# The next block's norm one pair later in two halves, the gated product split by token halves, and two output tiles held back in the last pair

### Which function is being tuned?

```python
def _moe_ref(x, w_in, w_out, alpha):            # 2304 x 512, d_ff 2048
    h = x @ w_in
    g = np.maximum(h, 0.0) + alpha * np.minimum(h, 0.0)
    return g @ w_out

def _moe2_ref(x, w_gate, w_val, w_out, rms_g):  # 2304 x 512, d_ff 1536
    rms = np.sqrt(np.mean(x * x, axis=-1, keepdims=True) + 1e-06)
    xn = x / rms * rms_g
    g = xn @ w_gate
    silu = g * (1.0 / (1.0 + np.exp(-g)))
    val = xn @ w_val
    return silu * val @ w_out

def reference(...):
    attn_out = _attn_ref(q, k, v)               # 4 x 8 x 576 x 64
    x = attn_out.transpose(0, 2, 1, 3).reshape(B * S, H * D)
    x = _moe_ref(x, ...)
    return _moe2_ref(x, ...)
```

### What does the change do?

- The next block's squares move from pair 0 to pair 1, in two halves with a wait of their own; the sum's split, the matmul and the root move from pair 1 to 2, the reciprocal's halves into pair 3, the scaling into pair 4. The load of the next block's `xn` is released by the sixth low part of the tokens and the token sums, not by the seventh.
- The gated product is split into `g2` by token halves (`h`), not by hidden chunks; tiles 3, 4, 5 are formed before 0, 1, 2.
- In the last pair VectorE adds output tiles 4 and 5 of the pair before only in `pair_end`, and splits `wo` ahead of product 2.
- In the first MLP's last half the pieces of block 0's norm sit in other chunks, and stand ahead of `chunk_lo`; the two weight splits are in chunks 10 and 12.

```diff
-    SQ0, SUM0, MS0, ROOT0, RINV0, SCALE0 = 1, 4, 5, 6, (7, 8), (9, 9, 10, 11)
-    WHI0, WLO0 = (8, 9), 12
+    SQ0, SUM0, MS0, ROOT0, RINV0, SCALE0 = 1, 4, 6, 6, (7, 8), (9, 9, 11, 11)
+    WHI0, WLO0 = (8, 9), (10, 12)
+        def y_tile(q):
+            return (q + YT // 2) % YT
# SyncE, load of the next block
-                    sp.wait_ge(s_tlo, NS * i)
+                    sp.wait_ge(s_tc, 8 * i)
+                    sp.wait_ge(s_tlo, NS * (i - 1) + 6)
# GpSimd
-                if i + 1 < NB2 and p == 0:
+                if i + 1 < NB2 and p == 1:
                     square_sums(i + 1)
# ScalarE
-            def norm(i):
+            def norm(i, j):
                 act.wait_ge(s_x2_in, 16 * i + 16)
-                for j in range(2):
-                    act.activation(tf[:, 2 * j:2 * j + 2, :], xn[:, 2 * j:2 * j + 2, :], ACT.Square).then_inc(s_sq, 1)
+                if i > 0:
+                    act.wait_ge(s_tlo, NS * i)
+                act.activation(tf[:, 2 * j:2 * j + 2, :], xn[:, 2 * j:2 * j + 2, :], ACT.Square).then_inc(s_sq, 1)
-            def g_hi(n, c):
-                act.wait_ge(s_g2, 4 * n + 3 + c)
+            def g_hi(n, h):
+                own = slice(h * TH, (h + 1) * TH)
+                act.wait_ge(s_g2, 4 * n + 4 - h)
                 if n > 0:
-                    act.wait_ge(s_y, YT * n)
-                act.activation(g2[:, c, 0, :], g2f[:, c, :], ACT.Copy).then_inc(s_g2hi, 1)
+                    act.wait_ge(s_y, YT * n - (YT // 2 if h else 0))
+                act.activation(g2[:, :, 0, own], g2f[:, :, own], ACT.Copy).then_inc(s_g2hi, 1)
             def pair_end(n):
+                g_hi(n, 1)
                 silu_of(n, 2)
                 g_hi(n, 0)
-                g_hi(n, 1)
             def pair(n):
-                if p == 1 and i + 1 < NB2:
-                    norm_hi(i + 1)
                 snapshot(n, 0, 0, 0)
                 snapshot(n, 0, 0, 1)
                 silu_of(n, 0)
+                if p == 1 and i + 1 < NB2:
+                    norm(i + 1, 0)
+                if p == 2 and i + 1 < NB2:
+                    norm_hi(i + 1)
...
-                if p == 1 and i + 1 < NB2:
+                if p == 2 and i + 1 < NB2:
                     norm_root(i + 1)
                 silu_of(n, 3)
                 out_hi(n)
-                if p == 0 and i + 1 < NB2:
-                    norm(i + 1)
+                if p == 1 and i + 1 < NB2:
+                    norm(i + 1, 1)
# VectorE
             def pair_end(n):
                 combine(n, 2)
+                g_lo(n, 1)
+                if n + 1 == NP:
+                    y_sum(n - 1, 4)
                 product(n, 3)
+                if n + 1 == NP:
+                    y_sum(n - 1, 5)
                 g_lo(n, 0)
-                g_lo(n, 1)
             def pair(n):
-                if p == 1 and next_block:
-                    norm_lo(i + 1)
                 combine(n, 0)
                 product(n, 0)
+                if p == 0 and i > 0:
+                    token_lo(i, 5)
+                if p == 2 and next_block:
+                    norm_lo(i + 1)
...
-                if p in (2, 3) and next_block:
-                    norm_inverse(i + 1, p - 2)
+                if p == 3 and next_block:
+                    norm_inverse(i + 1, 0)
                 if p == 4 and next_block:
-                    norm_scale(i + 1, 2)
-                    norm_scale(i + 1, 3)
+                    norm_scale(i + 1, 0)
+                    norm_scale(i + 1, 1)
...
-                y_sums(4, 5)
+                if more:
+                    y_sums(4, 5)
                 if p == 3 and next_block:
-                    norm_scale(i + 1, 0)
-                    norm_scale(i + 1, 1)
+                    norm_inverse(i + 1, 1)
+                if p == 4 and next_block:
+                    norm_scale(i + 1, 2)
+                    norm_scale(i + 1, 3)
...
+                if not more:
+                    out_lo(n)
                 product(n, 2)
-                out_lo(n)
+                if more:
+                    out_lo(n)
             def first_mlp(b, half, group, last=False):
...
                     run_steps(group, 2 * c + 1)
-                    chunk_lo(b, half, c)
                     if last:
...
-                        if c == WLO0:
-                            weight_lo(0, 0)
-                            weight_lo(0, 1)
-                        for j in TOPS0.get(c, ()):
+                        if c in WLO0:
+                            weight_lo(0, WLO0.index(c))
+                        for j in TOPS0.get(c - 1, ()):
                             token_lo(0, j)
+                    chunk_lo(b, half, c)
# TensorE
-            def down2(n, t):
-                r = YT * n + t
+            def down2(n, q):
+                r, t = YT * n + q, y_tile(q)
...
-                    if t == 0:
-                        pe.wait_ge(s_g2lo, 2 * n + c + 1)
+                    if q % (YT // 2) == 0 and c == 0:
+                        pe.wait_ge(s_g2lo, 2 * n + 1 + q // (YT // 2))
...
-                if p == 1 and i + 1 < NB2:
+                if p == 2 and i + 1 < NB2:
                     norm(i + 1)
```

More of the change, by code:

```diff
@@ L539, in store_block2 @@
             def store_block2(i):
-                for t in range(YT):
-                    sp.wait_ge(s_yacc, YT * (PB * (i + 1) - 1) + t + 1)
+                for q in range(YT):
+                    t = y_tile(q)
+                    sp.wait_ge(s_yacc, YT * (PB * (i + 1) - 1) + q + 1)
                     sp.dma_start(out[i * TB2 + t * P:i * TB2 + (t + 1) * P, :], yacc[:, t, :]).then_inc(s_y_out[t], 16)
@@ L970, in first_mlp @@
                         if c == SQ0:
-                            norm(0)
+                            norm(0, 0)
+                            norm(0, 1)
                         if c == SUM0:
@@ L1186, in combine @@
                         if n > 0:
-                            dve.wait_ge(s_g2lo, 2 * n - 1 + c // 2)
+                            dve.wait_ge(s_g2lo, 2 * n - c % 2)
                         dst = g2f[:, c // 2, c % 2 * TH:(c % 2 + 1) * TH]
@@ L1204, in product, with g_lo, y_sum @@
                 dve.tensor_tensor(own, own, val, ALU.mult).then_inc(s_g2, 1)
-            def g_lo(n, c):
-                dve.wait_ge(s_g2hi, 2 * n + c + 1)
-                dve.tensor_tensor(g2[:, c, 1, :], g2f[:, c, :], g2[:, c, 0, :].bitcast(f32), ALU.subtract
+            def g_lo(n, h):
+                own = slice(h * TH, (h + 1) * TH)
+                dve.wait_ge(s_g2hi, 2 * n + 2 - h)
+                dve.tensor_tensor(g2[:, :, 1, own], g2f[:, :, own], g2[:, :, 0, own].bitcast(f32), ALU.subtract
                                   ).then_inc(s_g2lo, 1)
-            def y_sum(n, t):
+            def y_sum(n, q):
                 i, p = n // PB, n % PB
-                r = YT * n + t
+                r, t = YT * n + q, y_tile(q)
                 dve.wait_ge(s_y, r + 1)
@@ L1261, in pair @@
                 if p == 0 and i > 0:
-                    token_lo(i, 5)
+                    token_lo(i, 6)
                 combine(n, 1)
@@ L1267, in pair @@
                     weight_lo(n + 1, 1)
-                y_sums(4, 5)
-                if p == 0 and i > 0:
-                    token_lo(i, 6)
+                if more:
+                    y_sums(4, 5)
                 if p == 3 and next_block:
-                    norm_scale(i + 1, 0)
-                    norm_scale(i + 1, 1)
+                    norm_inverse(i + 1, 1)
+                if p == 4 and next_block:
+                    norm_scale(i + 1, 2)
+                    norm_scale(i + 1, 3)
                 if later_block:
@@ L1284, in first_mlp @@
                     run_steps(group, 2 * c + 1)
-                    chunk_lo(b, half, c)
                     if last:
-                        if c == SUM0:
+                        if c == SUM0 + 1:
                             norm_lo(0)
@@ L1293, in first_mlp @@
                                 norm_scale(0, t)
-                        if c == WLO0:
-                            weight_lo(0, 0)
-                            weight_lo(0, 1)
-                        for j in TOPS0.get(c, ()):
+                        if c in WLO0:
+                            weight_lo(0, WLO0.index(c))
+                        for j in TOPS0.get(c - 1, ()):
                             token_lo(0, j)
+                    chunk_lo(b, half, c)
                 if last:
-                    for j in TOPS0_END:
+                    for j in TOPS0[C1 - 1] + TOPS0_END:
                         token_lo(0, j)
@@ L1441, in norm @@
                 else:
-                    pe.wait_ge(s_c, 6 * (PB * (i - 1) + 1) + 2)
+                    pe.wait_ge(s_c, 6 * (PB * (i - 1) + 2) + 2)
                 pe.wait_ge(s_eps, 3)
@@ L1464, in up2 @@
                         pe.wait_ge(s_c, 6 * (n - 1) + m + 1)
-                    if p == 2 and i + 1 < NB2 or n == 0:
+                    if p == 3 and i + 1 < NB2 or n == 0:
```

(4 more changed lines are left out.)

### What did one profiled run look like?

One profiled execution on the slowest core, in us unless ns is written; L12 is line 12 of the kernel. 1 busy time (PEld: TensorE's weight loads), 2 busy tenths in 40 slices (PEclk: granted clock), 3 DMA queues, 4 the chain that ended last, 5 costly groups with the idle time before them and its releaser, 6 DMA issues.

```text
span 1005.3 us, 19292 instructions
## 1 busy us (share of the span) xinstructions
PE 958.4 (95%) x6991; PEld 912.1 (91%) x6991; DVE 720.6 (72%) x1147; ACT 490.2 (49%) x1023; POOL 276.0 (27%) x299
## 2 busy tenths in 40 slices
PE   8889999999999999999999889999799999999996
PEld 7888999998999999999999879999689999999995
DVE  5887775775866758757538768898568899766764
ACT  6666444544444444444453664446364456445430
POOL 3656310002100002000054462273262283332200
PEclk9999999999999999999999899999989999999998
DMA  8831311113201023010131322223332223322201
GB/s 167 257 103 40 96 37 27 43 27 85 59 20 48 13 65 99 20 49 2 41 102 43 108 64 63 64 68 90 121 100 63 64 88 91 137 64 63 64 22 63
DMA packets 126033, 71.27 MB, mean 71 GB/s; under 512 B 61668, under 2 KB 115448, under 8 KB 125944
## 3 DMA queue, kind: packets, MB, share of 16 engines
q1 hardware_dynamic: 121800, 69.02, 24.1%
q10 hardware_dynamic: 4144, 1.03, 0.6%
HBM read 60.60 MB, written 9.44 MB: 70 GB/s over the span
## 4 chain that ended last, share of the span: by engine, by line
PE 78%; DVE 10%; issue 5%; ACT 3%; DMA 2%; POOL 1%; SPq 0%; DVEq 0%; ACTq 0%
PE banks L1486 24%; PE banks L1433 16%; PE banks L1419 15%; PE banks L1543 14%; DVE pos L1130 2%; PE banks L1400 2%; PE banks L1384 2%; DMA xn<-x_scratch 1%; POOL ss L724 1%; PE banks L1376 1%; PE banks L1362 1%; PE banks L1371 1%; PE banks L1388 1%; PE banks L1405 1%; DVE g1lo L1137 1%
## 5 line engine op out<-in xcount | busy, mean ns | idle before, releaser
L1486 PE MATMUL banks<-tops_front,wst 128*128 128x384 f32 x864 | 158.1, 341 | 13.0 <-ACT g2f L904 10.9
L1486 PEld LDWEIGHTS banks<-tops_front,wst 128*128 128x128 f32 x864 | 154.3, 193 | 14.0 <-ACT g2f L904 11.6
L1543 PE MATMUL banks<-wo,g 128*128 128x512 f32 x648 | 156.0, 394 | 5.2 <-DVE g L1208 5.2
L1543 PEld LDWEIGHTS banks<-wo,g 128*128 128x128 f32 x648 | 122.3, 190 | 30.0 <-issue 5.6
L1433 PE MATMUL banks<-g1hi,W_front 128*128 128x288 f32 x640 | 145.0, 303 | 0.0
L1419 PE MATMUL banks<-xhi,W_front 128*128 128x288 f32 x640 | 144.0, 301 | 0.0
L1130 DVE SCALAR_TENSOR_TENSOR pos<-neg,coef,pos 128x288 f32<-128x288 f32 x128 | 78.8, 616 | 82.8 <-ACT neg L836 82.4
L1486 PE MATMUL banks<-tops_back,wst 128*128 128x384 f32 x648 | 119.3, 336 | 1.2 <-DVE tops_back L1165 1.2
L1486 PEld LDWEIGHTS banks<-tops_back,wst 128*128 128x128 f32 x648 | 114.0, 188 | 4.4 <-issue 1.7
L835 ACT ACTIVATE pos<-banks 128x288 f32<-128x288 f32 x128 | 52.0, 407 | 128.4 <-PE banks L1419 128.0
L1433 PEld LDWEIGHTS banks<-g1hi,W_front 128*128 128x128 f32 x640 | 106.7, 188 | 2.1
(11 more groups left out here) (158 smaller groups left out, 1939.3 us busy)
## 6 DMA issues: line engine op xcount, KB each, us to landing
wst_raw<-in_moe_w_gate_dram SPq DMA_DIRECT2D x36, 256.0 KB, 3.3
wst_raw<-in_moe_w_val_dram SPq DMA_DIRECT2D x36, 256.0 KB, 4.2
wo_raw<-in_moe_w_out_dram SPq DMA_DIRECT2D x36, 256.0 KB, 4.5
x_scratch<-xbuf SPq DMA_DIRECT2D x8, 576.0 KB, 3.7
xn<-x_scratch SPq DMA_DIRECT2D x3, 1536.0 KB, 7.0
out_dram<-yacc SPq DMA_DIRECT2D x18, 256.0 KB, 2.0
vwin<-in_v_dram SPq DMA_DIRECT2D x90, 51.0 KB
W_raw<-in_moe_w_in_dram SPq DMA_DIRECT2D x16, 256.0 KB, 5.8
```

What stands on the lines that cost most here:

```text
L1486: last = pe.matmul(bank[:, 0:TH], w, x, start=starts and t + j == 0, stop=(t == 1 and j == 2), skip_group_check=not starts)
L1543: last = pe.matmul(y_b[r % 2][:, :], g, wo[n % 2][:, c, w, :], start=(c == 0 and j == 0), stop=(c == 1 and j == 2))
```

### How long did it take before?

| what | value |
|---|---|
| time, median of 3 runs | 1004.22 us (1004.09 to 1007.14) |
| profiled execution: its own time, its span | 1007.12 us, 1005.3 us |
| granted TensorE clock, mean | 0.983 of full speed |
| TensorE matmul busy | 958.4 us, 95% |
| VectorE busy | 720.6 us, 72% |
| ScalarE busy | 490.2 us, 49% |
| GpSimd busy | 276.0 us, 27% |
| chain that ended last | TensorE 78%, VectorE 10%, issue 5%, ScalarE 3% |

### What was expected?

TensorE was taken to bound the second MLP, leaving its idle time to win: 22.6 us plus 7 us of slower matmuls, 29.6 us, less 1.5 us of new waits, gave 28 us, so 976 us, range 971 to 985 us.

### Faster or slower?

New time over old: 0.9762, so faster.

The changed kernel takes 980.67 us (median of 4 runs, 980.27 to 984.01) beside 1005.1 us for the kernel before (1004.09 to 1007.14): ratio 0.9762, 95% interval 0.9734 to 0.9790, so faster by 24 us. The profiled execution took 981.07 us, its span is 979.2 us and its mean granted TensorE clock 1.0 (before 0.983).

The account below looks back on a forecast made before the run.

Parts of the forecast that it names:

- TensorE's idle time is all that can be won: Second MLP: TensorE bounds it, its pairs follow without a gap between block changes, so only its idle time is left.
- The block changes: Second MLP, block changes: both silu waits (10.9 us) and the 2.1 us on the bank copies should go.
- The end: Last pair: sums of tiles 4 and 5 no longer delay product and split; their matmuls cover the split; 5.2 us go.
- The first MLP: First MLP's last half: weight splits taken in two chunks instead of together (5.58 us); most of 4.4 us on g1lo goes.
- New short waits: VectorE's second reciprocal in pair 3's late slot and chunk_lo behind the norm's pieces: 1.5 us of new waits.
- The clock: Matmuls run slower after a TensorE stop, 0.31 us per idle us; scaled to 22.6 us, an estimated 7 us gained.
- The rival, pieces of 2 to 3 us that delay every pair: Pieces delay g1lo per chunk, g's split per pair: 18 pairs, 1.9 us each, cost 34 us; 1010 us; chance slower 0.03.

### Why was the prediction right, and where its sum was off?

The prediction was 976 us in a range of 971 to 985 us; measured were 980.67 us. The main cause of the gain is that TensorE's stops went, with the slow matmuls behind them. The stops were the wait for the late landing of the next block's input at the second block change (7.9 us), two stops at the first block change (3.0 and 2.1 us) and the wait for the last split (5.2 us). In the profiled executions the block changes take 18.1 us less and the end 6.9 us less. The first MLP's end gives 3.6 us, other pairs 0.4 us, and new waits take 6.9 us back: 22.1 us in all, beside 24 us by the medians.

- *TensorE's idle time is all that can be won in a stage where it otherwise never stops.* This held, if the slow matmuls behind the stops are counted with it. A steady pair takes 22.85 us before and after.
- *The block changes: both silu waits (10.9 us) and the 2.1 us on the bank copies go; with the clock's share (0.31 us per idle us) 17.0 us.* They went, and the stages became 18.1 us shorter. The norm's move together with the earlier release of the load, and nothing else, gave 10.5 us, with 6 us of new cost in pairs 4 and 5 already taken off. But the reason given was half of it: for the second, larger stop, releasing the load earlier was nearly enough by itself, 10.2 us with the norm still in pair 0 and 0.5 us of new waiting on bank copies. The move was needed for the 3.2 us stop of the first block change, where the load waits for the first MLP's result. The 2.1 us on the bank copies did go, but their size is one execution's: three other traces with the same work there show 0.4 to 0.5 us, behind matmuls that were 1.6 us slower.
- *The end: 5.2 us go, with the clock 6.8 us.* They went, 6.9 us: with token halves and the two tiles held back, TensorE no longer waited at the end and the kernel took 997.35 us for 1004.54. With holding back alone 2.0 us of wait stayed. The halves without holding back were not run.
- *The first MLP: most of the 4.4 us goes; the sum took all of it, with the clock 5.8 us.* This step was wrong by the idle time: 3.4 us stayed. The two weight splits no longer make one long wait, but VectorE has the same work (9.85 of 10 us busy from 550 to 560 us), and three short waits took its place. What this part earned, 3.4 us in two pairs of traces, is mostly the clock: 0.8 us is idle time, 2.6 us faster matmuls. From 545 to 560 us the granted clock was 0.77 in the change without this part and 1.00 with it.
- *New short waits: 1.5 us.* This term was mis-sized most. TensorE waits 4.8 us anew (3.4 us for the adding of output tiles, 1.4 us for bank copies), all of it in pairs 4 and 5 of the blocks 0 and 1, and these pairs became 6.9 us longer; pair 5 of block 0 takes 26.10 us instead of 22.85. I had looked for the cost at the second reciprocal in pair 3, and no wait appeared there. It arose two pairs later: the last two scalings moved to the end of pair 4, ahead of product 2, and GpSimd's token sums, which wait for them, moved onto the start of pair 5. With reciprocals and scaling one place earlier, all these waits vanished and the kernel took 976.48 us; pairs 4 and 5 took 91.9 us instead of 98.3. Holding only GpSimd's sums back in that kernel brought waits of 3.3 us and 3.4 us of time back, 4.4 us of 6.5 by the traces.
- *The clock: 7 us.* The size held (6.1 us from the first sum of squares on), its form did not. I scaled 0.31 us per idle us. The runs show no such proportion: 36 output matmuls took 8.59 us after a wait of 2.0 us, which is their steady time within 0.2 us, and 10.90 us after 5.2 us, while six of them took 2.05 us for 1.55 after another wait of 2.0 us.
- *The rival, pieces of 2 to 3 us that delay every pair.* It did not come in every pair; in kind it came in pairs 4 and 5 of two blocks, for 6.9 us.

Term by term the forecast was 17.0 + 6.8 + 5.8 - 1.5 = 28 us, and the stages of the two traces give 18.1 + 6.9 + 3.6 - 6.9 with 0.4 elsewhere, 22.1 us. The miss is the new waits (5.4 us more) and the end of the first MLP (2.2 us less), softened by 1.6 us at the other places. That the medians came out 2 us nearer to the forecast is not explained by any of these terms: each trace is one execution, and executions of one kernel differ by 2 us and more (980.27 to 984.01 us for the changed kernel).

### What carries over to other kernels?

When a chain of steps (norm, reciprocal, scale, sums) is moved later, follow it to its last member and its last engine: the price here stood two pairs behind the place where it was looked for, where GpSimd's sums met VectorE's fullest stretch. Before moving work out of the way of a late load, try to release the load earlier; for a few lines that gave 10.2 us here, beside 10.5 us for release and move together. Where an engine is full, a new order only moves the wait, but breaking one long stop of TensorE into short ones still paid here through the clock, 2.6 us. And count a stop from start to start of the matmuls around it: the listed waits of 4.8 us stood for 6.9 us.

### What did the hardware show that was not expected?

The cost of a stop in slower matmuls is no fixed share of it. After single waits of 1.5 us the six matmuls behind took 1.66 us for 1.55. After 2.0 us 36 output matmuls ran at full speed once (8.59 us); twice six of them were slower (2.05 and 2.22 us for 1.55), and the 12 up matmuls behind those took 3.45 and 3.29 us for 2.27. After 3.2 us, 36 up matmuls took 8.10 us for 6.4; after 3.0 us in the kernel before they took 6.52 us, and the fall came behind the next stop, of 2.1 us, where 12 took 3.92 us for 2.4. After 5.2 us 36 output matmuls took 10.16 us in the kernel before and 10.90 us in the one with the norm's move, for some 8.5.

TensorE's granted clock fell in all six kernels that stop 2.8 us for the low part of g1, and not at a fixed distance. From 545 to 560 us it averaged 0.77 to 0.89 of full speed in five of them; in the change without the first MLP's part it was 0.50, the level of 1.2 GHz instead of 2.4, from 551.1 to 555.1 us. In the sixth, with the norm's move alone, it was 1.00 up to 560 us and 0.79 from there to 568 us, behind two further waits of 1.7 and 1.8 us.

VectorE's steps grow beside GpSimd's sums by kind: the product with both inputs in SBUF took 1.37 us for 0.56 us and the low part of g 1.81 us for 0.95 us, while combining with a PSUM bank as one input took 0.54 us either way. The low part is slow in both kernels whose lines are shown, because both have sums beside it; the product is slow only where the sums last longer. The Trainium skill, page "SBUF — State Buffer", section "Who interferes with whom", states that VectorE instructions with two SBUF inputs contend with GpSimd instructions that read SBUF, and those with one do not. The trace agrees: 1.37 us for 0.56 with two, 0.54 us unchanged with one.
